# Attention scores of three chunks from stacked halves, with four slots for queries and keys

## What was changed

For pairs 2 to 15 the scores of chunks 0, 1 and 2 are made by two matmuls per head on all 128 partitions, in place of three per head on 64 partitions and one for the mask. Twelve transfers per pair within the on-chip memory build the operands: the high part of the queries above the low part, the high part of the keys twice, and a third and fourth tile with the high queries above three mask rows and the low keys above three mask columns. Chunks 3 and 4 are made as before. Queries and keys get four slots. The second pair is split by ScalarE and VectorE in iteration 0, GpSimd splits two pairs ahead, four memsets on VectorE and some small work on GpSimd prepare the masks, and the first loads of expert weights move to later iterations.

```diff
+            def stack(p):
+                r, c = p % 2, p % QK_SLOTS
+                sp.wait_ge(qk_ready, split(p))
+                if p >= STACKED + 2:
+                    sp.wait_ge(scores_ready, CHUNKS * (p - 1))
+                q, k = slice(0, TW), slice(QW, QW + TW)
+                for h in range(2):
+                    head = slice(h * D, (h + 1) * D)
+                    for dst, src in ((q_both[r][0:D, h, :], qk_hi[c][head, q]), (k_twice[r][0:D, h, :], qk_hi[c][head, k]),
+                                     (k_twice[r][D:P, h, :], qk_hi[c][head, k]), (q_both[r][D:P, h, :], qk_lo[c][head, q]),
+                                     (q_mask[r][0:D, h, :], qk_hi[c][head, q]), (k_mask[r][0:D, h, :], qk_lo[c][head, k])):
+                        sp.dma_start(dst.bitcast(F32), src.bitcast(F32)).then_inc(stacked[r], 16)
...
-            for p in range(2, PAIRS):
+            load_qk(3)
+            for p in range(1, PAIRS):
+                if p > 1:
+                    load_v(p)
                 if p + 1 < PAIRS:
-                    load_qk(p + 1)
-                load_v(p)
-                if p == PAIRS - 3:
-                    load_w1(0)
+                    stack(p + 1)
+                if p + 3 < PAIRS:
+                    load_qk(p + 3)
+                if p == PAIRS - 2:
+                    sp.wait_ge(scores_ready, CHUNKS * (PAIRS - 2))
                     load_w1(1)
                     load_w2(0)
+                if p == PAIRS - 1:
+                    sp.wait_ge(scores_ready, CHUNKS * (PAIRS - 1))
+                    load_w1(0)
...
-                if t + 1 < PAIRS:
-                    split_qk(t + 1)
+                if t > 0 and t + 2 < PAIRS:
+                    split_qk(t + 2)
                 if t < PAIRS:
                     split_v(t)
+                if t == 0:
+                    split_qk(2)
...
+            for r in range(2):
+                for t in (q_mask, k_mask):
+                    nc.vector.memset(t[r][D:P, :, :].bitcast(F32), 0.0).then_inc(masks_zeroed, 1)
...
+                if t == 0:
+                    q, k = slice(0, QW), slice(QW, QK)
+                    dve.wait_ge(qk_second, 1)
+                    nc.vector.scalar_tensor_tensor(qk_lo[1][:, q], qk_raw[1][:, q], SCALE, qk_hi[1][:, q].bitcast(F32),
+                                                   ALU.mult, ALU.subtract).then_inc(qk_second_lo, 1)
+                    dve.wait_ge(qk_second, 2)
+                    nc.vector.tensor_tensor(qk_lo[1][:, k], qk_raw[1][:, k], qk_hi[1][:, k].bitcast(F32),
+                                            ALU.subtract).then_inc(qk_second_lo, 1)
...
+                if p >= STACKED and c < TALL:
+                    for h in range(2):
+                        for n, (x, y) in enumerate(((q_both, k_twice), (q_mask, k_mask))):
+                            last = nc.tensor.matmul(banks[:, b + h, 0:(c + 1) * P], x[p % 2][:, h, c * P:(c + 1) * P],
+                                                    y[p % 2][:, h, 0:(c + 1) * P], start=n == 0, stop=n == 1)
+                    last.then_inc(scores_ready, 1)
+                    return
```

More of the change, by code:

```diff
@@ L118, in place_h @@
             return top
+        weights = top
         for r in range(2):
@@ L137, in block_attention_moe, with place_qk @@
         above = top
[L139 to L142, removed]
+        STACKED = 2
+        TALL = 3
+        TW = TALL * P
+        QK_SLOTS = 4
+        qk_hi, qk_lo, qk_raw = [None] * QK_SLOTS, [None] * QK_SLOTS, [None] * QK_SLOTS
+        q_both, q_mask, k_twice, k_mask = [None] * 2, [None] * 2, [None] * 2, [None] * 2
+        def place_qk(r, top):
             qk_hi[r], top = place(f"qk_hi{r}", [P, QK], F32R, top)
@@ L145, in block_attention_moe, with place_stack @@
             qk_lo[r], top = place(f"qk_lo{r}", [P, QK], F32R, top)
+            return top
+        def place_stack(r, top):
+            q_both[r], top = place(f"q_both{r}", [P, 2, TW], F32R, top)
+            q_mask[r], top = place(f"q_mask{r}", [P, 2, TW], F32R, top)
+            k_twice[r], top = place(f"k_twice{r}", [P, 2, TW], F32R, top)
+            k_mask[r], top = place(f"k_mask{r}", [P, 2, TW], F32R, top)
+            return top
+        top = place_stack(0, weights)
+        for r in range(2):
+            top = place_qk(r, top)
+        assert top <= shared - 4 * E * UNIT
+        top = shared
+        v_split, v_raw = [None] * 2, [None] * 2
+        for r in range(2, 4):
+            top = place_qk(r, top)
         assert top >= first_hidden
@@ L162, in block_attention_moe @@
         pT_lo, top = place("pT_lo", [P, 2, PT], F32R, top)
+        top = place_stack(1, top)
         top = max(top, above)
@@ L195, in block_attention_moe @@
         first_loaded = [sem(f"first_loaded{n}") for n in range(4)]
-        qk_loaded = [sem(f"qk_loaded{r}") for r in range(2)]
+        qk_loaded = [sem(f"qk_loaded{r}") for r in range(QK_SLOTS)]
+        qk_second = sem("qk_second")
+        qk_second_lo = sem("qk_second_lo")
+        stacked = [sem(f"stacked{r}") for r in range(2)]
+        masks_cleared = sem("masks_cleared")
+        masks_zeroed = sem("masks_zeroed")
+        masks_made = sem("masks_made")
+        masks_placed = sem("masks_placed")
         qk_first = sem("qk_first")
@@ L267, in scores_of, with stacks, split @@
             return banks[:, b + h, 0:(c + 1) * P] if c < FULL else banks[:, b:b + 2, 0:HALF]
+        STACKS = 12
+        def stacks(p):
+            return stacked[p % 2], 16 * STACKS * ((p - STACKED) // 2 + 1)
+        def split(p):
+            return 2 * (p - STACKED + 1)
         def x_cols(p):
@@ L355, in load_qk, with place_masks @@
             def load_qk(p):
-                wait(sp, scores_ready, CHUNKS * (p - 1))
-                sp.dma_start(qk_raw[p % 2][:, :], qk[p]).then_inc(qk_loaded[p % 2], 16)
+                wait(sp, scores_ready, CHUNKS * (p - QK_SLOTS + 1))
+                sp.dma_start(qk_raw[p % QK_SLOTS][:, :], qk[p]).then_inc(qk_loaded[p % QK_SLOTS], 16)
+            def place_masks():
+                sp.wait_ge(masks_made, 2)
+                sp.wait_ge(masks_zeroed, 4)
+                for r in range(2):
+                    for h in range(2):
+                        sp.dma_start(q_mask[r][D:D + TALL, h, :].bitcast(F32), x_sum[0:TALL, 0, 0:TW]).then_inc(masks_placed, 16)
+                        sp.dma_start(k_mask[r][D:D + TALL, h, :].bitcast(F32), x_moved[0:TALL, 0:TW]).then_inc(masks_placed, 16)
+            def stack(p):
[10 more added lines that the diff above has]
+                        sp.dma_start(dst.bitcast(F32), src.bitcast(F32)).then_inc(stacked[r], 16)
             def load_v(p):
@@ L445, in _ @@
             load_v(0)
+            load_qk(2)
+            place_masks()
             load_v(1)
-            load_qk(2)
-            for p in range(2, PAIRS):
+            load_qk(3)
+            for p in range(1, PAIRS):
+                if p > 1:
+                    load_v(p)
                 if p + 1 < PAIRS:
-                    load_qk(p + 1)
-                load_v(p)
-                if p == PAIRS - 3:
-                    load_w1(0)
+                    stack(p + 1)
[3 more added lines that the diff above has]
+                    sp.wait_ge(scores_ready, CHUNKS * (PAIRS - 2))
                     load_w1(1)
                     load_w2(0)
+                if p == PAIRS - 1:
+                    sp.wait_ge(scores_ready, CHUNKS * (PAIRS - 1))
+                    load_w1(0)
                 if p == 3:
@@ L492, in _, with make_masks @@
             nc.gpsimd.memset(prob_sum[:, FULL, 1, 0:1], 1.0).then_inc(zeroed, 1)
+            def make_masks():
+                nc.gpsimd.memset(x_sum[0:TALL, 0, 0:TW], 0.0).then_inc(masks_cleared, 1)
+                nc.gpsimd.memset(x_moved[0:TALL, 0:TW], 0.0).then_inc(masks_cleared, 1)
+                ones = x_sum[0:TALL, 0, 0:TW].rearrange("p (c w) -> p c w", w=P)[:, :, 0:BLOCK]
+                masked = x_moved[0:TALL, 0:TW].rearrange("p (c w) -> p c w", w=P)[:, :, BLOCK:P]
+                for n, (at, value) in enumerate(((ones, 1.0), (masked, MASKED))):
+                    pool.wait_ge(masks_cleared, n + 1)
+                    nc.gpsimd.affine_select(out=at, in_=at, compare_op=ALU.not_equal, fill=value, base=0,
+                                            pattern=[[-1, TALL], [0, BLOCK]], channel_multiplier=1).then_inc(masks_made, 1)
             def sum_gates():
@@ L509, in split_qk @@
             def split_qk(p):
-                r = p % 2
-                pool.wait_ge(qk_loaded[r], 16 * ((p + 1) // 2 if r else p // 2))
+                r = p % QK_SLOTS
+                pool.wait_ge(qk_loaded[r], 16 * (p // QK_SLOTS + (1 if r else 0)))
                 nc.gpsimd.tensor_scalar(qk_hi[r][:, QW:QK], qk_raw[r][:, QW:QK], 1.0, 1.0, ALU.mult,
@@ L515, in split_qk @@
                                         ALU.mult).then_inc(q_scaled, 1)
-                pool.wait_ge(q_scaled, p)
```

(27 more changed lines are left out.)

## The computation

```python
# q, k, v: (4, 8, 576, 64) float32; block-causal attention with blocks of 64
scores = scale * np.matmul(q, k.transpose(0, 1, 3, 2))
mask = block_i >= block_j
scores = np.where(mask, scores, -1000000000.0)
scores = scores - np.max(scores, axis=-1, keepdims=True)
attn = np.exp(scores)
attn = attn / (np.sum(attn, axis=-1, keepdims=True) + 1e-09)
x = np.matmul(attn, v)                    # then reordered to (2304, 512)
# mixture of 4 experts, w1 (4, 512, 1024), w2 (4, 1024, 512)
p = domain_probs / (domain_probs.sum(-1, keepdims=True) + 1e-09)
for e in range(4):
    h = np.maximum(x @ w1[e], 0.0)
    out += p[:, e:e + 1] * (h @ w2[e])
```

## The kernel as it stood

| What | Value |
| --- | --- |
| Time of the profiled execution | 966.23 us |
| Span of the profile | 964.4 us |
| TensorE matmul, busy | 952.8 us (99%) |
| VectorE, busy | 753.9 us (78%) |
| ScalarE, busy | 503.7 us (52%) |
| GpSimd, busy | 169.5 us (18%) |
| Chain that ended last | TensorE 92%, ScalarE 3%, VectorE 2% |
| Loads of queries and keys | 608.0 KB each, 3.8 us from issue to landing |

### Profiler output for the unedited kernel

How to read it: one execution, slowest core, us unless ns; L and a number is a source line. 1 busy time by engine, 2 the same in 40 slices (tenths; PEclk the granted TensorE clock), 3 DMA queues, 4 the chain that set the end, 5 groups by cost and what they waited for, 6 DMA issues and landing times.

```text
span 964.4 us, 16462 instructions
## 1 busy us (share of the span) xinstructions
PE 952.8 (99%) x6306; PEld 850.6 (88%) x6306; DVE 753.9 (78%) x1284; ACT 503.7 (52%) x937; POOL 169.5 (18%) x225
## 2 busy tenths in 40 slices
PE   8999999999999999999999999999999999999998
PEld 7888888888999899998999999899998999999997
DVE  6999999999999998666667866666786766677765
ACT  7999999954454444434434433343443334344543
POOL 7799988810000000000000000000000000000000
PEclk9999999999999999999999999999999999999999
DMA  3342334047566557876656676665667666565752
GB/s 108 87 136 86 85 89 148 15 145 249 179 198 225 184 196 249 251 226 207 217 182 202 205 255 224 207 216 176 202 210 237 224 208 209 180 205 186 238 193 92
DMA packets 71582, 176.79 MB, mean 183 GB/s; under 512 B 27088, under 2 KB 28624, under 8 KB 71504
## 3 DMA queue, kind: packets, MB, share of 16 engines
q1 hardware_dynamic: 71504, 175.73, 56.5%
HBM read 154.18 MB, written 21.53 MB: 182 GB/s over the span
## 4 chain that ended last, share of the span: by engine, by line
PE 92%; ACT 3%; DVE 2%; issue 2%; DVEq 0%
PE banks L1138 41%; PE banks L1282 33%; PE banks L1098 5%; PE banks L1243 5%; PE banks L1119 4%; PE banks L1077 3%; ACT probs L611 2%; ACT x_moved L622 1%; DVE x_sum L799 1%; DVE pT_lo L790 1%; PE banks L1130 1%; PE banks L1158 0%; PE banks L1083 0%; DVE neg_max L765 0%; DVE total L933 0%
## 5 line engine op out<-in xcount | busy, mean ns | idle before, releaser
L664 ACT CAST h_hi<-h_sum 128x512 fp32r<-128x512 f32 (+2 forms) x224 | 145.9, 652 | 366.2 <-DVE h_sum L873 232.2
L1282 PE MATMUL banks<-w_hi,h_hi 128*128 128x256 f32 x896 | 253.6, 283 | 0.0
L1282 PE MATMUL banks<-w_lo,h_hi 128*128 128x256 f32 x896 | 253.5, 283 | 0.0
L1282 PE MATMUL banks<-w_hi,h_lo 128*128 128x256 f32 x896 | 253.0, 282 | 0.0
L1138 PE MATMUL banks<-x_lo,w_hi 128*128 128x512 f32 (+1 forms) x640 | 237.5, 371 | 0.1
L1138 PE MATMUL banks<-x_hi,w_lo 128*128 128x512 f32 (+1 forms) x640 | 236.9, 370 | 0.0
L1138 PE MATMUL banks<-x_hi,w_hi 128*128 128x512 f32 (+1 forms) x640 | 235.4, 368 | 0.0
L873 DVE SCALAR_TENSOR_TENSOR h_sum<-banks,gate 128x512 f32<-128x512 f32 (+1 forms) x160 | 101.9, 637 | 135.2 <-PE banks L1138 135.1
L1282 PEld LDWEIGHTS banks<-w_hi,h_lo 128*128 128x128 f32 x896 | 171.5, 191 | 5.3 <-DVE w_lo L849 0.2
L1282 PEld LDWEIGHTS banks<-w_lo,h_hi 128*128 128x128 f32 x896 | 171.5, 191 | 4.9
L1282 PEld LDWEIGHTS banks<-w_hi,h_hi 128*128 128x128 f32 x896 | 171.5, 191 | 0.0
(11 more groups left out here) (104 smaller groups left out, 1229.4 us busy)
## 6 DMA issues: line engine op xcount, KB each, us to landing
w_raw<-w SPq DMA_DIRECT2D x131, 512.0 KB, 3.7
w_hi<-sums_d SPq DMA_DIRECT2D x48, 512.0 KB, 5.7
w_lo<-sums_d SPq DMA_DIRECT2D x48, 512.0 KB, 6.5
w_late<-w SPq DMA_DIRECT2D x29, 512.0 KB, 4.3
qk_raw<-qk SPq DMA_DIRECT2D x15, 608.0 KB, 3.8
sums_d<-w_hi SPq DMA_DIRECT2D x16, 512.0 KB, 5.6
sums_d<-w_lo SPq DMA_DIRECT2D x16, 512.0 KB, 6.7
v_raw<-v SPq DMA_DIRECT2D x32, 160.0 KB, 2.9
```

The lines of the kernel that those rows point to most:

```text
L664: nc.scalar.copy(h_hi[r][:, first:end, 0:half], h_sum[r][:, first:end, 0:half]).then_inc(h_hi_done, 1)
L1282: last = nc.tensor.matmul(banks[:, P_BANK[p], words], x[r][:, a, tokens], y[r][:, w, :], start=i == 0 and t == 0 and m == 0, stop=i == STA ...
```

## Forecast, written ahead of the run

The prediction took TensorE, though not alone, to bound the attention stage. From 967.2 us it took 5.6 us saved in 14 pairs and added 1.8 us for the start: about 963.4 us, range 958.8 to 967.8 us.

## Timing with the edit

New time over old: 1.0072, so slower.

The changed kernel takes 974.02 us (median of 4 runs, 972.56 to 978.24) against 967.35 us before on the same chip. The ratio is 1.0072, with a 95% interval of 1.0052 to 1.0093: slower by 0.7%, 6.7 us. The profiled execution took 972.56 us and spans 970.8 us, 6.4 us more than before.

A forecast was written before the change was run, and what follows sets the result against it.

The forecast's parts named there:

- The change acts on TensorE's own time: Attention stage: TensorE, busy 11.06 of 11.35 us, bounds it; shorter scores of chunks 0 to 2 save about 0.6 us per pair.
- two thirds of it counts: Attention stage: as ScalarE was almost out of slack, 0.4 us of TensorE's saving counts per pair, 5.6 us in 14 pairs.
- 0.65 us of free time on ScalarE: Attention stage, stretch of 11.35 us: ScalarE is busy 10.70 us, so the period can hardly fall by more than 0.65 us.
- Four of each make 0.24, 0.44 and 0.68 us: Stacked scores of chunks 0 to 2: four matmuls of 128, 256 and 384 columns each, 1.36 us in all per pair.
- the 1.94 us that I read there: Scores in the kernel before, per pair: 1.11 us for chunks 0 and 1 together plus 0.83 us for chunk 2.
- I charge 1.8 us: Start: memsets delay first scores about 1.4 us, second pair's split adds about 1 us on VectorE; some caught up, 1.8 us charged.
- They have nearly a whole iteration to land: Twelve transfers per pair: 1.2 MB more on a queue 0.29 busy, expected to land in time for the scores.
- The strongest counter-case: Stacked operands land late: each of 14 pairs waits some 0.6 us more than it saves, about 975 us; slower overall: chance 0.15.

## Review

### Why the prediction was wrong

**The outcome.** I forecast 963.4 us, a gain of 3.8 us, made of 5.6 us saved in 14 pairs less 1.8 us at the start. Measured were 974.02 us against 967.35 us. The main cause is a start that cost 5.4 us in the profiled executions, with no saving per pair to set against it (11.73 us per iteration after, 11.72 us before). Both are read from the spread of the inverse sums, four transposes on TensorE that occur once per iteration: that of pair 0 came at 32.69 us in place of 27.33 us. Nearly all of the rest is a wait of 1.0 us, in the profiled execution, for operands that landed late.

**"The change acts on TensorE's own time" and two thirds of it counts.** This is the step that failed. I took TensorE's work for what bounds the period of an iteration. The iteration is a loop through three engines that does not pass the scores of chunks 0 to 2. It reads so in the timelines of the changed kernel, ScalarE, then VectorE, then TensorE, then ScalarE again:

```profile
119.55 0.37 ACT L706 CAST pT_hi<-banks 128x256 fp32r<-128x256 f32 x1 [0.47 <-PE banks L1222]
...
124.91 0.74 ACT L700 ACTIVATE probs<-banks,neg_max 128x576 f32<-128x576 f32 x1
125.55 0.19 ACT L700 ACTIVATION_READ_ACCUMULATOR probs<-banks,neg_max 128x1 f32 x1
...
125.77 0.17 DVE L870 TENSOR_REDUCE sum_eps<-prob_sum 128x10 f32<-128x20 f32 x1 [0.37 <-ACT probs L700]
...
129.41 0.68 DVE L907 TENSOR_TENSOR x_sum<-banks,x_sum 128x512 f32<-128x512 f32 x1
130.00 0.68 DVE L887 TENSOR_TENSOR pT_lo<-banks,pT_hi 128x512 fp32r<-128x512 f32 x1
...
130.83 0.30 PE L1222 MATMUL banks<-ident,probs 128*128 128x128 f32 x1
...
131.28 0.38 ACT L706 CAST pT_hi<-banks 128x256 fp32r<-128x256 f32 x1 [0.47 <-PE banks L1222]
```

From 119.55 to 125.74 us ScalarE runs almost without a gap; VectorE takes over at 125.77 and frees the transposes' bank at about 130.68; TensorE transposes at 130.83; ScalarE starts again at 131.28, 11.73 us after the first line. Three runs bear it out. With one of three score products left out of the kernel before (chunks 0 to 2 of pairs 2 to 15), TensorE had less to do, yet the period stayed 11.72 us, and the time was 967.71 us against 967.16 us. With two exchanges of order the loop is shorter: VectorE takes the low part that frees the transposes' bank before it scales an output, and GpSimd scales the tail's probabilities before it widens the inverse sums. The period fell to 11.39 us in both kernels: 963.17 us for the kernel before and 970.54 us for the changed one. GpSimd's exchange alone, in the changed kernel, left the period at 11.73 us. The mistake in reading was to take 0.65 us of free time on ScalarE as room for a faster TensorE. Most of ScalarE's free time was a wait inside the loop (0.40 us before one cast in the kernel before, 0.47 us in the changed one), and a wait of TensorE of 0.19 us for VectorE in each iteration of the kernel before was a sign that it did not lead. That stage's chain of waits still ran mostly through TensorE, and it did not show that a second path ended at nearly the same time.

**"Four of each make 0.24, 0.44 and 0.68 us".** Mis-sized. This was my estimate for the stacked matmuls of chunks 0, 1 and 2, and it was too small. A stacked matmul of 128 columns steps by 0.11 us, not 0.06. The weight loads start 0.11 us apart too, which I take as the reason; no run tests it. Chunks 0 and 1 took about 1.0 us where I summed 0.68 (1.23 us to the transposes, 0.2 us of it a wait for VectorE), and chunk 2 took 0.78 us where I summed 0.68. So the scores themselves save about 0.15 us per pair, not 0.6. By luck a term that I had left out makes up for most of this: three steps from other matmuls into the 64-row scores and back were shortened by 0.17, 0.15 and 0.08 us. My estimate from all these steps is between 0.5 and 0.6 us per pair; TensorE's busy time fell by 0.33 us per window of 11.35 us (11.06 to 10.73 us). None of it shortened the period. The Trainium skill, "TensorE: Matmul & The Clock Gate", section "LDWEIGHTS (loading the stationary operand)", says that a weight load's time goes by its columns; an estimate by its formula is 0.107 us for 128 columns. The trace agrees, with loads 0.11 us apart.

**Why there was little to save in the scores.** The two halves of the array were not idle before. The 64-row matmuls of the two heads ran side by side: a pair of them with 384 columns stepped by 0.28 us (121.99 to 122.27), where two stacked ones step by 0.17 us each, 0.34 us. Three such pairs against four full matmuls leave little. My sum had this on its side of the kernel before, in the 1.94 us that I read there. The Trainium skill, "TensorEngine Tiling (Array Packing)", section "Key Properties", states that different tiles can load weights and multiply in parallel; the trace agrees, with 0.28 us for two.

**"I charge 1.8 us" for the start.** The terms, memsets on VectorE and the split of the second pair, were there and too small: the start cost 5.4 us. The memsets took four times 0.70 us and delayed the first scores by 1.39 us (4.44 to 5.83 us), as estimated. The low parts of the second pair took 1.35 and 1.22 us on VectorE where I had 1 us for the split, and they put the row maxima of chunk 3 back from 10.33 to 13.54 us. By the six transposes that follow, the delay was 3.19 us. The other 2.17 us had no term in my sum: TensorE had idled for 1.50 and 1.20 us, and between 15 and 23 us its granted clock was 0.57 of full speed in the changed kernel and 1.00 before, so six transposes took 1.51 us in place of 0.85 us. I had expected some of the start to be caught up. Nothing was, since every later iteration runs at the period of the loop. With the memsets on GpSimd and without the second pair's split (pair 1 scored from pair 0's operands), the spread of pair 0 came at 28.86 us and the time was 969.35 us, 4.7 us lower. Memsets on GpSimd alone gave 973.77 us. With that split back on GpSimd as well, and stacking from pair 3, the time was 972.99 us, since TensorE waited 4.37 us for GpSimd there.

**"They have nearly a whole iteration to land".** This was said of the twelve transfers per pair, and was too kind. Their issues alone take 7.5 us of an 11.73 us iteration, most of them 0.60 us each, and after 2.2 us to land about 1.4 us is to spare before the scores that use them. The four gate loads ahead of one such group use it up: TensorE waited 1.00 us before pair 6's scores in the changed kernel and 2.61 us in the run with memsets on GpSimd. In the kernel without the second pair's split, moving the gate loads to iteration 14 removed that wait (1.65 us there). But the last pair's values then came 2.76 us late for GpSimd, which splits the first expert weights behind them, and TensorE waited 2.62 us for that split: 970.92 us against 969.35 us without the move. With the transfers ahead of the values in the changed kernel, GpSimd waited up to 3.82 us for values and the time was 974.20 us. The strongest counter-case that I had named, stacked operands late in each of 14 pairs at 975 us, lies near the measured time by coincidence and is not its cause: in the profiled execution they were late once.

**What stays open.** The changed kernel's four runs range over 5.7 us, the kernel before's over 0.4 us; only the fastest was profiled, so how much of the slower ones is late transfers and how much the clock at the start is not known. Nor is it shown that the half clock comes with the change: another run of the changed kernel had a mean clock of 1.000 and took 972.63 us, as long as the profiled one at 0.996, and TensorE's early steps can be long in the kernel before as well. So the 3.19 us of the start are told by the work added there, and the 2.17 us only by this one trace. What holds the opened loop at 11.39 us in both kernels is not settled either.

### What to carry to other kernels

An engine that is busy for 97% of a stage need not set its pace. Follow the iteration once around, from an operation to the same operation one period later, and see whether the work that is to be saved lies on that circle; a run that simply leaves some of that work out answers it at once. A deeper look-ahead has to be paid for before the first iteration by some engine, and a steady stage with a fixed period gives nothing of it back. Moving a load elsewhere in a full queue needs a look at what then stands behind it.

### What the runs showed of the hardware

Transfers within on-chip memory, 96 KB each as 64 rows of 1,536 bytes, mostly held the issuing queue for 0.60 us. A load of 608 KB held it for 0.34 us in the kernel before, but for 0.58 us right behind twelve such transfers in the changed kernel. So the size of a transfer alone does not set its issue time. What does, no run shows. The transfers landed 2.2 to 2.6 us after issue at the median, and up to 5.6 us.

In the changed kernel TensorE idled for 1.50 us and then, from 15.89 to 17.09 us, for 1.20 us. Its granted clock was 0.61 of full speed between 15 and 17 us and 0.50 (1.2 GHz) from 17 to 21 us. The kernel before idled for 1.27 us ahead of the same six transposes, and its granted clock was 1.00 from 15 to 23 us.

The first microseconds also vary without a change to them. With one product left out of pairs 2 to 15, which touches nothing ahead of pair 2's scores, the profiled execution took 970.33 us where the median was 967.71 us. In it TensorE kept its long steps until about 21 us: six transposes at 14.57 us took 1.52 us (0.85 us in the kernel before), and eight at 18.03 us took 1.97 us (1.31 us). The spread of pair 0 was at 30.95 us in place of 27.33 us. The granted clock of that stretch reads 1.00, so here the steps, and not the clock's column, show the slow part.
